# Attention with decay: key mixing on VectorE, the last level's r on ScalarE, and the state products ahead of the value products

## The edit

Three things move. The keys for the quads (`k_mix`) are computed on VectorE, one instruction for each of the four places in a quad, with the factors in PSUM (`ps_mix`), and are laid out by place instead of in shifted rows. `r_late` is computed on ScalarE, one instruction for each of the four places. In `values` all state products of the group come first, then the wait for `a_done`, then all value products; before, the wait came first and the two kinds alternated by batch. Only the first state product of a bank carries the start flag.

```diff
-        k_mix = sb("k_mix", [128, QUAD * QW])
+        k_mix = sb("k_mix", [128, QUAD, TB])
...
-            def mix_k(c, q):
+            def late_r(c, q):
                 c, q = c + q // Q, q % Q
                 act.wait_ge(rk_in[q % 2], 16 * (2 * c + q // 2 + 1))
-                act.wait_ge(quad_done, 4 * c + q)
-                tokens = rk[q % 2][:, K_T, :].rearrange("p (m s) -> p s m", s=QUAD)
-                for d, scale in enumerate((wu_sb[:, 1, q:q + 1], 1.0, pw_up[:, q, 1:2], pw_up[:, q, 2:3])):
-                    nc.scalar.activation(distance(d), tokens[:, 0:QUAD - d, :], ACT.Copy,
-                                         scale=scale).then_inc(mix_done, 1)
+                act.wait_ge(level_done, START + NL * (4 * c + q))
+                b = LEVELS[POOL_LEVELS]
+                src = by_head(q).rearrange("p a h (n t i) -> p (a h n) t i", t=2, i=b)[:, :, 1, :]
+                dst = r_late[:, :, :, :].rearrange("p a h (n i) -> p (a h n) i", i=b)
+                for p in range(b):
+                    nc.scalar.activation(dst[:, :, p], src[:, :, p], ACT.Copy,
+                                         scale=pw_up[:, q, p:p + 1] if p else 1.0).then_inc(r_late_done, 1)
...
-            def late_r(c, q):
+            def mix_k(c, q):
                 c, q = c + q // Q, q % Q
                 dve.wait_ge(rk_in[q % 2], 16 * (2 * c + q // 2 + 1))
-                dve.wait_ge(level_done, START + NL * (4 * c + q))
-                b = LEVELS[POOL_LEVELS]
-                src = by_head(q).rearrange("p a h (n t i) -> p (a h n) t i", t=2, i=b)[:, :, 1, :]
-                dst = r_late[:, :, :, :].rearrange("p a h (n i) -> p (a h n) i", i=b)
-                pw = ps_up[:, q, 0:b].unsqueeze(1).broadcast_to([128, TB // b, b])
-                nc.vector.tensor_tensor(dst, src, pw, ALU.mult).then_inc(r_late_done, 1)
+                dve.wait_ge(quad_done, 4 * c + q)
+                tokens = rk[q % 2][0:PR, K_T, :].rearrange("p (m s) -> p m s", s=QUAD)
+                for s in range(QUAD):
+                    nc.vector.tensor_tensor(
+                        k_mix[0:PR, s, :].rearrange("p (m s) -> p m s", s=QUAD)[:, :, 0:s + 1], tokens[:, :, 0:s + 1],
+                        ps_mix[0:PR, q, QUAD - 1 - s:QUAD].unsqueeze(1).broadcast_to([PR, TB // QUAD, s + 1]),
+                        ALU.mult).then_inc(mix_done, 1)
...
-                            at_col = s * (QW - 1) + a * C + j * HC
-                            last = nc.tensor.matmul(scores[rows, a, :, :, s], k_mix[:, at_col:at_col + HC],
+                            at_col = a * C + j * HC
+                            last = nc.tensor.matmul(scores[rows, a, :, :, s], k_mix[:, s, at_col:at_col + HC],
                                                     r[:, a, :, m, s], start=True, stop=True)
...
-                pe.wait_ge(a_done, 2 * (group + 1))
                 pe.sem_inc(passed_pe, 1)
                 for a in range(B):
                     cols = slice(a * C, (a + 1) * C)
                     for par in range(2):
                         at_head = par * HP
                         nc.tensor.matmul(ps_y[at_head:at_head + D, cols],
                                          state[at_head:at_head + D, q, a, :], r_st[q % 2][at_head:at_head + D, a, :],
-                                         start=True, stop=False, skip_group_check=True)
+                                         start=a == 0, stop=False, skip_group_check=True)
+                pe.wait_ge(a_done, 2 * (group + 1))
+                for a in range(B):
+                    cols = slice(a * C, (a + 1) * C)
                     for par in range(2):
                         at_head = par * HP
                         last = nc.tensor.matmul(ps_y[at_head:at_head + D, cols],
```

More of the change, by code:

```diff
@@ L88 @@
 COPIES = sum(ACT_COPIES)
-QW = TB + QUAD
 def build(nc, rk_groups, v_groups, wu, dp, w_up, w_dn, masks, ident, out, p_rows):
@@ L174, in build @@
         ps_dn = ps[:, 5, 0:Q * HC].rearrange("p (q c) -> p q c", c=HC)
-        ps_up = ps[:, 5, Q * HC:Q * HC + Q * QUAD].rearrange("p (q c) -> p q c", c=QUAD)
+        ps_mix = ps[:, 5, Q * HC:Q * HC + Q * QUAD].rearrange("p (q c) -> p q c", c=QUAD)
         ps_acc = [ps[:, 2:5, :], ps[:, 5:8, :]]
@@ L251, in spread @@
             return ap.unsqueeze(1).broadcast_to(shape)
-        def distance(d):
-            run = k_mix[:, d * (QW - 1):QUAD * QW - d]
-            return run.rearrange("p (w m s) -> p w m s", w=QUAD - d, s=QUAD)[:, :, 0:TB // QUAD, 0]
         def by_head(q):
@@ L369, in _ @@
         def _(pool):
-            nc.gpsimd.memset(k_mix[:, :], 0.0).then_inc(cleared, 1)
+            nc.gpsimd.memset(k_mix[:, :, :], 0.0).then_inc(cleared, 1)
             nc.gpsimd.memset(state[:, :, :, :], 0.0).then_inc(cleared, 1)
@@ L472, in _ @@
             nc.scalar.activation(ps_dn, pw_dn[:, :, HC:C], ACT.Copy).then_inc(in_bank, 1)
-            nc.scalar.activation(ps_up, pw_up[:, :, 0:QUAD], ACT.Copy).then_inc(in_bank, 1)
+            nc.scalar.activation(ps_mix[:, :, 0:QUAD - 1], pw_dn[:, :, C - QUAD + 1:C], ACT.Copy).then_inc(in_bank, 1)
+            nc.scalar.activation(ps_mix[:, :, QUAD - 1], wu_sb[:, 1, :], ACT.Copy).then_inc(in_bank, 1)
             act.wait_ge(nat_t, 1)
@@ L535, in front @@
                 if more:
-                    mix_k(c, q + 1)
+                    late_r(c, q + 1)
             def split_x(c, tile):
@@ L552, in _ @@
             act.wait_ge(wu_in, 16)
-            act.wait_ge(tables, 1)
-            act.wait_ge(cleared, 1)
-            mix_k(0, 0)
+            late_r(0, 0)
             front(0, 0)
@@ L765, in front @@
                     scale_k(c, q + 1, range(PREDS, NL))
-                    late_r(c, q + 1)
+                    mix_k(c, q + 1)
             def new_state(c, q):
@@ L780, in split_x @@
                                         ALU.subtract).then_inc(x_ready, 1)
-            dve.wait_ge(in_bank, 2)
+            dve.wait_ge(in_bank, 3)
             scale_k(0, 0, range(NL))
-            late_r(0, 0)
+            mix_k(0, 0)
             dve.wait_ge(cleared_a, 4)
@@ L976, in levels @@
                     else:
-                        pe.wait_ge(r_late_done, group + 1)
+                        pe.wait_ge(r_late_done, LEVELS[POOL_LEVELS] * (group + 1))
                     if lev == 0:
```

## The computation

```python
def _attn_ref(r, k, v, w, u):
    B, H, S, D = r.shape                      # 4, 8, 768, 48
    state = np.zeros((B, H, D, D), dtype=np.float32)
    for t in range(S):
        kt, vt, rt = (k[:, :, t], v[:, :, t], r[:, :, t])
        cur = np.einsum('bhd,bhe->bhde', u[None] * kt, vt)
        y[:, :, t] = np.einsum('bhd,bhde->bhe', rt, state + cur)
        state = w[None, :, :, None] * state + np.einsum('bhd,bhe->bhde', kt, vt)
    return y

def _moe_ref(x, domain_probs, w1, w2):        # 3072 x 384, 4 experts of 1024
    p = domain_probs / (domain_probs.sum(-1, keepdims=True) + 1e-09)
    for e in range(E):
        out += p[:, e:e + 1] * (np.maximum(x @ w1[e], 0.0) @ w2[e])

def _moe2_ref(x, w_in, w_out):                # hidden width 2048
    h = x @ w_in
    return (h * np.cos(h)) @ w_out
```

## Baseline

| what | before |
|---|---|
| median of three runs | 1408.32 us |
| profiled execution, its own time | 1409.2 us |
| its span | 1407.4 us |
| busy PE / DVE / ACT / POOL over the span | 98% / 57% / 46% / 29% |
| state products (line 1015), 60 to 200 us, mean of one | 288 ns |
| value products (line 1020), same stretch | 293 ns |
| VectorE's `r_late` (line 726), 128x512, mean | 675 ns |
| VectorE's `k_sc` (line 710), 112x256, mean | 408 ns |
| ScalarE's `k_mix` (line 487), 512 / 384 / 256 / 128 elements, mean | 1265 / 926 / 766 / 526 ns |
| VectorE idle before line 752, 60 to 200 us, 17 times | 35.9 us |
| VectorE idle before line 771, same stretch, 16 times | 15.2 us |

### One profiled run, no edit

The page is one execution under the profiler, slowest core; times in us unless marked ns, Lnnn a source line. Parts: engine busy times, 40 slices in busy tenths (PEclk is TensorE's granted clock), DMA queues, the critical chain, the costliest instruction groups (busy, mean ns, idle before and its releaser), DMA issues.

```text
span 1407.4 us, 25810 instructions
## 1 busy us (share of the span) xinstructions
PE 1377.8 (98%) x9558; PEld 1125.2 (80%) x9558; DVE 798.4 (57%) x1019; ACT 644.1 (46%) x1137; POOL 405.2 (29%) x303
## 2 busy tenths in 40 slices
PE   8999989999999999999999999999999999999998
PEld 5777767888888888888888888888878888888886
DVE  6656652653333343333343333345699899899887
ACT  7999982221211111111112112122577777777775
POOL 7888853110101101101101001011254344344332
PEclk9999998999999999999999999999999999999999
DMA  5665641110110110101101101101100000000011
GB/s 207 223 229 205 227 163 49 39 37 23 38 37 16 37 37 20 59 18 37 37 15 38 43 15 37 37 15 37 30 0 23 23 23 23 0 22 0 23 45 68
DMA packets 24121, 79.38 MB, mean 56 GB/s; under 512 B 3985, under 2 KB 4113, under 8 KB 21009
## 3 DMA queue, kind: packets, MB, share of 16 engines
q1 hardware_dynamic: 23936, 78.88, 16.7%
q10 hardware_dynamic: 144, 0.00, 0.0%
HBM read 69.38 MB, written 4.77 MB: 53 GB/s over the span
## 4 chain that ended last, share of the span: by engine, by line
PE 73%; issue 12%; ACT 5%; POOL 5%; DVE 4%; POOLq 0%; ACTq 0%; DVEq 0%
PE ps L1043 33%; PE ps L1053 32%; POOL h_lo L446 3%; PE ps L1015 2%; PE ps L1020 2%; ACT a_half L528 2%; ACT a_sb L502 2%; POOL w_split L410 1%; DVE h_ang L869 1%; DVE h_ang L873 1%; PE ps L982 1%; DVE ang_tmp L866 1%; PE ps L993 0%; PE ps L1033 0%; PE ps L954 0%
## 5 line engine op out<-in xcount | busy, mean ns | idle before, releaser
L1053 PE MATMUL ps<-h_hi,w_split 128*128 128x512 f32 x1728 | 580.5, 390 | 3.8 <-POOL h_lo L446 3.5
L1043 PE MATMUL ps<-x_hi,w_split 128*128 (+1 forms) x1728 | 581.2, 391 | 1.9 <-DVE h_lo L792 1.9
L792 DVE SCALAR_TENSOR_TENSOR h_lo<-ps,h_hi 128x512 fp32r<-128x512 f32 x192 | 132.7, 691 | 474.1 <-ACT h_hi L599 474.1
L599 ACT ACTIVATE h_hi<-ps 128x512 fp32r<-128x512 f32 x192 | 114.9, 598 | 621.4 <-PE ps L1043 621.4
L1053 PEld LDWEIGHTS ps<-h_hi,w_split 128*128 128x128 f32 x1728 | 324.3, 188 | 76.8 <-POOL h_lo L446 9.2
L1043 PEld LDWEIGHTS ps<-x_hi,w_split 128*128 128x128 f32 x1728 | 325.9, 189 | 70.8 <-DVE h_lo L792 2.2
L1043 PE MATMUL ps<-x_lo,w_split 128*128 (+1 forms) x864 | 337.3, 390 | 0.0
L1053 PE MATMUL ps<-h_lo,w_split 128*128 128x512 f32 x864 | 336.2, 389 | 0.0
L410 POOL TENSOR_TENSOR w_split<-w_raw,w_split 128x512 f32 (+1 forms) x72 | 101.9, 1417 | 695.3 <-ACT w_split L549 695.3
L446 POOL TENSOR_TENSOR h_lo<-h_ang,h_hi 128x512 fp32r<-128x512 f32 x96 | 127.8, 1331 | 256.9 <-ACT h_hi L623 256.9
L1043 PEld LDWEIGHTS ps<-x_lo,w_split 128*128 128x128 f32 x864 | 163.0, 189 | 33.8
(11 more groups left out here) (75 smaller groups left out, 1007.0 us busy)
## 6 DMA issues: line engine op xcount, KB each, us to landing
rk<-rk_groups SPq DMA_DIRECT2D x24, 1280.0 KB, 5.5
p_bc<-p_rows SPq DMA_DIRECT2D x48, 256.0 KB, 3.2
w_raw<-w_up SPq DMA_DIRECT2D x12, 768.0 KB, 5.1
w_raw<-w_dn SPq DMA_DIRECT2D x12, 768.0 KB, 5.5
vv<-v_groups SPq DMA_DIRECT2D x24, 256.0 KB, 2.8
out<-acc SPq DMA_DIRECT2D x5, 768.0 KB, 3.8
x_lo<-y_sb SPq DMA_DIRECT2D x36, 96.0 KB, 2.6
x_lo<-y_sb SPq DMA_DIRECT2D x12, 64.0 KB, 2.4
```

Of the source, the lines that this page charges most:

```text
L599: nc.scalar.activation(h_hi[k % HB][:, :], ps[:, k % 2, :], ACT.Relu).then_inc(relu_hi, 1)
L792: nc.vector.scalar_tensor_tensor(h_lo[k % HB][:, :], ps[:, k % 2, :], 0.0, h_hi[k % HB][:, :].bitcast(F32), ALU.max, ALU.subtract).then_in ...
L1043: last = nc.tensor.matmul(ps[:, k % 2, :], up(parity, w, i, k % FT), x[:, i, ds(col, TB)], start=i == 0 and n == 0, stop=i == KT - 1 and n ...
L1053: last = nc.tensor.matmul(ps_acc[half][:, m, :], down(parity, w, ft, m), h[k % HB][:, :], start=ft == 0 and n == 0, stop=ft == FT - 1 and ...
```

## Forecast, written ahead of the run

TensorE was to be its own limit, floored by the rk-buffer loop at about 7.15 us a group; 0.65 to 0.9 us saved in some 22 groups, 14 to 20 us, taken as 18, gave 1390 us, range 1380 to 1398.

## Timing with the edit

Run time went down by 1.1%.

The changed kernel takes 1391.93 us (median of four runs, 1389.22 to 1394.02) against 1408.12 us before (four runs): ratio 0.9885, 95% interval 0.987 to 0.9901, that is 16.2 us less. The profiled execution's span is 1387.4 us against 1407.4. These two executions, from which the traces come, lie 20.0 us apart, further than the medians.

The account below looks back on a forecast made before the run.

Parts of the forecast that it names:

- the filled wait: Attention stage: state products, needing no scores, run while TensorE waits for ScalarE's scores; about 0.65 us a group saved.
- a possible extra of up to 1 us: State and value products on TensorE: without the seven changes of shape, an estimated up to 1 us less.
- The price of the changes: TensorE: four alternating 128-column instructions cost 0.36 us; sixteen alike of 48 columns 0.36 us, 0.53 with the tail.
- ScalarE's relief: ScalarE, almost as full as TensorE, loses four multiplications of about 3.4 us and gets four of some 2 us.
- The floor: Loop over the two rk buffers: 14.3 us for two groups, so no group falls below about 7.15 us.
- The 0.9 us a group at the top of its sum: Upper end of the predicted saving of 0.65 to 0.9 us in some 22 of the 24 groups.
- 1.9 us in place of 0.68 us: VectorE's new work a group against its old, said to be hidden because VectorE idles over 3 us a group.
- The way to a slower kernel: VectorE's strided writes cost double, delaying r_st and merges over 1 us beyond idle time: 1425 us; chance of slower 0.07.

## Looking back

### Why the prediction was right, and where its account was not

**The time.** 1390 us was forecast, 1391.93 us measured; a saving of 18 us against 16.2. The range of 1380 to 1398 held it.

**The main cause.** The gain comes from keeping TensorE's products of one kind together, once ScalarE is relieved of the keys. State products (48 rows by 48 columns of weights) and value products (128 by 48) used to alternate by batch, seven changes of kind in a group, and each costs TensorE 0.14 us: the products of a group took 2.74 us with seven changes, 2.46 us with five and 1.92 us with one. With the kinds together but the wait for the scores still ahead of both, the kernel took 1390.27 us, as fast as the whole change, and a group 7.26 us instead of 8.07. The Trainium skill, page "TensorEngine Tiling (Array Packing)", section "Key Properties", says that changing the tiling mode, not just the tile, drains TensorE. The trace agrees: weight loads stand still for 0.18 us at each change between the two tiles and not between value products and the next state's products, which share one. Whether it is that drain inside the engine no run shows.

**The step that failed: the filled wait.** The prediction counted as certain that the state products would run in TensorE's wait for the scores, 0.65 us a group, and called the changes of kind a possible extra of up to 1 us. It is the other way round. With the grouping alone the path over the scores shrinks by 0.82 us of products a group, to 7.26 us, and stands next to the 7.11 us of the load loop, so the filled wait has next to nothing to add. The filled wait is not worthless by itself: with all seven changes kept and one state product moved ahead of the wait, the time fell from 1407.52 to 1400.08 us. There it stops, because TensorE's own work with seven changes takes 7.51 us a group. The two gains overlap, they do not add.

The sizes were only roughly worked out. The 0.65 us are a mean that holds one wait of 2.0 us; the other sixteen average 0.57. The price of the changes came from setting four products of 128 columns against sixteen of 48, which are not alike; like with like, it is the 0.82 us above. That the sum still met the time is in part luck: what held it to the right size was the floor below, not the wait that it was built on.

**ScalarE's relief.** The prediction said that ScalarE runs almost as full as TensorE and let its lighter load go without a share in the sum. It is a condition: with the new order of the products alone and the keys still on ScalarE the kernel took 1402.42 us, 6.0 us less than before, and the copies of the keys headed the chain of waits. With the keys on VectorE and `r_late` on ScalarE but the old order of the products it took 1407.52 against 1408.38 us, a ratio of 0.9996 (0.9984 to 1.0008). The parts give 6.0 us and nothing, together 16.2: ScalarE's work and the path over the scores are nearly equally long, and only the change of both moves the end.

**The floor.** This step was right and kept the forecast from overshooting. The prediction put the loop over the two buffers of r and keys (load, GpSimd's four levels, the last products) at 14.3 us for two groups; the chain after shows 14.22 us. (The 0.9 us a group at the top of its sum lay past the 0.85 us that this floor leaves.) TensorE's own work would allow 6.64 us a group, 1.4 us below the 8.0 us before; over the 23 steps from group to group the saving was 0.82 us each in the profiled pair, 0.70 by the medians. With the blocks that GpSimd needs loaded first the chain was TensorE alone, at those 6.64 us, and the time 1386.28 us.

**VectorE.** It was forecast to hide 1.9 us in place of 0.68 us; the four instructions took 2.06 us by their means, 1.78 us end to end, and its wait for ScalarE's merges fell from 35.9 us (17 times) to 19.1 us (16 times) between 60 and 200 us without running out. The way to a slower kernel, VectorE delaying the merges by more than its idle time, did not come.

**Still open.** The kernel with the split load fills the wait too; how it would run with the wait first was not tried. From the 7.26 us of the path over the scores and TensorE's 6.64 us, the filled wait should be worth up to 0.6 us a group there, an estimate. And the two kinds of product differ in their operands as well as in the tile; no run separates these.

### What to carry to other kernels

When two engines' paths through a loop are nearly as long, time both halves of a change alone before crediting either: here 6 us and nothing made 16. Look at the weight loads' idle time inside a stretch in which TensorE counts as fully busy; here the cost of alternating tiles hid there, and putting products of one kind together gained more than moving them into a wait. Work out the next limit from the trace before summing gains, because it caps them.

### What the runs showed of the hardware

A change between state products (48x48 tile) and value products (128x48 tile) costs TensorE 0.14 us: 2.74 us with seven changes, 2.46 with five, 1.92 with one. In four-byte elements, VectorE's multiplication by a factor in PSUM needs 398 ns for 128 elements a partition, read and written one out of every four, nearly as long as the 426 ns for 256 taken two out of four; 384 take 552 ns and 512 take 687 ns. ScalarE's copy of 128 elements, read one out of eight and written one out of four, takes 451 ns with a constant factor and 526 ns with a factor per partition.
